# A fused attention, mixing and expert kernel on one core: a longer TensorE loop, an earlier up step, and keys stored once

### Which function is being tuned?

```python
# 1. attention in chunks of 32, each with 8 memory keys and a context of 16 left, 8 right
for c in range(nc):
    k_full = np.concatenate([mem_k, k[:, :, l_start:r_end]], axis=2)
    v_full = np.concatenate([mem_v, v[:, :, l_start:r_end]], axis=2)
    scores = scale * np.matmul(q_c, k_full.transpose(0, 1, 3, 2))
    a = np.exp(scores - np.max(scores, axis=-1, keepdims=True))
    a = a / (np.sum(a, axis=-1, keepdims=True) + 1e-09)
    out[:, :, c_start:c_end] = np.matmul(a, v_full)
# 2. mixing with the position before, up, relu squared, down, gate
xk = mu_k * x + (1.0 - mu_k) * x_prev          # x_prev: x of the position before
xr = mu_r * x + (1.0 - mu_r) * x_prev
k = np.maximum(xk @ w_k, 0.0)                  # 512 -> 1024 (the "up" step)
v = k * k @ w_v                                # 1024 -> 512
x = v / (1.0 + np.exp(-(xr @ w_r)))
# 3. one of 8 experts for each position (it may be the one of the position before)
h = np.maximum(x[b, s] @ w1[e], 0.0)
out[b, s] = p[e] * (h @ w2[e])
```

### What was edited?

The keys of a tile are stored once, as a span of 176 for each head; the four chunks read windows of 64 in it that begin at 0, 40, 72 and 112 (the memory keys stand in it three times, and the rows of the values are ordered to match). VectorE's maximum, subtraction, denominator and norm take both banks of PSUM in one instruction each where there were two. TensorE's loop runs from tile 0 to 7: tile 0 transposes a zeroed XN as "tile -1", so the counts of four semaphores shift by one, and TensorE no longer waits for the constants before its first scores. The scores of tiles 10 and 11 go to the banks 2 and 3. The four quarters of the first pair's up step are laid with tiles 8, 9, 10 and 11. There is a third raw buffer for weight chunks, and the chunks and the mixing of the first pair stand at other tiles. The layout on the host changes with it (its code is left out below).

```diff
+WINDOW = (0, 40, 72, 112)
+KSPAN = WINDOW[-1] + KEYS
-QW, KW, VWT = HP * P, HP * CPT * KEYS, HP * CPT * VW
+QW, KW, VWT = HP * P, HP * KSPAN, HP * CPT * VW
-CHUNK_AT = {2: 0, 3: 1, 4: 2, 5: 3, 9: 4, 10: 5}
+CHUNK_AT = {2: 0, 3: 1, 4: 2, 5: 3, 8: 4, 11: 5}
+SCALED_AT, SPLIT_AT = {6: 0, 9: 1}, {7: 0, 10: 1}
+LOOPED = 8
+ONE_PAIR = range(LOOPED + 2, NT)
...
+        RAW.append(place("RAW2", [P, CH1], at=wlo + N1 * CH1 + 2 * XGW + 4))
...
+        PSUM = pb("PSUM", (P, 8 * 512))
+        PS = [PSUM[:, 512 * i:512 * i + 512] for i in range(8)]
+        def both(i, n, width):
+            return PSUM[:, 512 * i:512 * i + 1024].rearrange("p (a m) -> p a m", a=2)[:, :, 0:n * width] \
+                .rearrange("p a (h k) -> p a h k", k=width)
...
         def _(pe):
-            pe.wait_ge(const_in, 48)
-            def scores(t, u, first):
-                pe.wait_ge(const_in, 48)
+            def scores(t, u, first, one_pair=False):
+                at = 2 if one_pair else 2 * u
                 if first:
                     pe.wait_ge(qk_loaded[u], 16)
                 else:
-                    pe.wait_ge(sub_done, t - 1)
+                    pe.wait_ge(sub_done, t if one_pair else t - 1)
...
-                                PS[2 * u + par][CHUNK * c:CHUNK * (c + 1), hp * KEYS:(hp + 1) * KEYS],
-                                q[r, hp, c * CHUNK:(c + 1) * CHUNK], k[r, hp, c, :], start=True, stop=True)
+                                PS[at + par][CHUNK * c:CHUNK * (c + 1), hp * KEYS:(hp + 1) * KEYS],
+                                q[r, hp, c * CHUNK:(c + 1) * CHUNK], k[r, hp, WINDOW[c]:WINDOW[c] + KEYS],
+                                start=True, stop=True)
...
             scores(0, 0, True)
             scores(1, 1, True)
-            attention(0, True)
-            with pe.Fori(1, NPAIR - 2) as g:
-                attention(g, False)
-            probs_transposed(NT - 4, 0, False)
-            scores(NT - 2, 0, False)
-            x_transposed(NT - 5, 1, False)
-            values(NT - 4, 0, False)
-            probs_transposed(NT - 3, 1, False)
-            scores(NT - 1, 1, False)
-            for q, t in ((0, NT - 3), (1, NT - 2), (2, NT - 1)):
-                if q:
-                    probs_transposed(t, t % 2, False)
+            with pe.Fori(0, LOOPED // 2) as g:
+                for u in range(2):
+                    t = 2 * g + u
+                    probs_transposed(t, u)
+                    scores(t + 2, u, False)
+                    x_transposed(t - 1, 1 - u)
+                    values(t, u)
+            for q, t in enumerate(range(LOOPED, NT)):
+                probs_transposed(t, t % 2)
+                if t + 2 < NT:
+                    scores(t + 2, t % 2, False, True)
                 up(0, q, True, (0,))
-                x_transposed(t - 1, (t - 1) % 2, False)
-                values(t, t % 2, False)
+                x_transposed(t - 1, (t - 1) % 2)
+                values(t, t % 2)
                 up(0, q, True, (1,))
-            x_transposed(NT - 1, 1, False)
-            up(0, 3, True)
+            x_transposed(NT - 1, (NT - 1) % 2)
...
 (ScalarE)
                 probs_out(t, u, t < 2)
-                if t >= NT - 2:
-                    relu_square(0, t - (NT - 2), True)
+                if t > LOOPED:
+                    relu_square(0, t - LOOPED - 1, True)
...
-                for q in range(2, 4):
+                if first:
+                    weight_hi(len(CHUNK_AT))
+                for q in range(3 if first else 2, 4):
                     relu_square(g, q, first)
-                    if first:
-                        weight_hi(len(CHUNK_AT) + q - 2)
...
+                if first:
+                    weight_hi(len(CHUNK_AT) + 1)
                 sigmoid(g, 0, first)
...
 (VectorE; the subtraction, the denominator and the norm likewise)
-                for par in range(2):
-                    last = nc.vector.tensor_reduce(
-                        MX[:, u, par * HP:(par + 1) * HP],
-                        PS[2 * u + par][:, 0:HP * KEYS].rearrange("p (h k) -> p h k", k=KEYS),
-                        AX.X, ALU.max)
-                last.then_inc(max_done, 1)
+                nc.vector.tensor_reduce(m, both(at, HP, KEYS), AX.X, ALU.max).then_inc(max_done, 1)
...
 (GpSimd)
             for n in range(N1):
-                if n >= 2:
-                    pool.wait_ge(wlo_done, n - 1)
-                else:
-                    pool.wait_ge(scores_done, n + 2)
-                if n == len(CHUNK_AT):
-                    pool.wait_ge(pv_done, NT - 2)
-                pool.dma_start(RAW[n % 2][:], wmix[:, n * CH1:(n + 1) * CH1]).then_inc(raw_loaded[n % 2], 16)
+                if n >= 3:
+                    pool.wait_ge(wlo_done, n - 2)
+                pool.wait_ge(scores_done, n + 2 if n < N1A else min(n + 5, NT))
+                pool.dma_start(RAW[n % 3][:], wmix[:, n * CH1:(n + 1) * CH1]).then_inc(raw_loaded[n % 3], 16)
```

More of the change, by code:

```diff
@@ L34 @@
 VW = DH + 1
-QW, KW, VWT = HP * P, HP * CPT * KEYS, HP * CPT * VW
+WINDOW = (0, 40, 72, 112)
+KSPAN = WINDOW[-1] + KEYS
+QW, KW, VWT = HP * P, HP * KSPAN, HP * CPT * VW
 QKW = QW + KW
 INW = QKW + VWT
+QKP = 3 * 512
 NPAIR = NT // 2
@@ L54 @@
 C_NF, C_POS, C_EXP, C_SLOT, CW = 508, 520, 584, 648, 816
-CHUNK_AT = {2: 0, 3: 1, 4: 2, 5: 3, 9: 4, 10: 5}
-SLAB = 52800
+CHUNK_AT = {2: 0, 3: 1, 4: 2, 5: 3, 8: 4, 11: 5}
+SCALED_AT, SPLIT_AT = {6: 0, 9: 1}, {7: 0, 10: 1}
+LOOPED = 8
+ONE_PAIR = range(LOOPED + 2, NT)
+SLAB = 52808
 FRESH_AT = -1.5 * 2.0 ** -23
@@ L153, in moe_program @@
         WLO = place("WLO", [P, N1 * CH1], F32R)
-        SB = place("SB", [P, 2 * CH2])
+        SB = place("SB", [P, 2 * XGW + 4 + CH1])
         inner = top[0]
@@ L163, in moe_program @@
         ZR = place("ZR", [P, 2, XGW], at=wlo + N1 * CH1)
-        QK = [place(f"QK{i}", [P, QKW]) for i in range(2)]
+        RAW.append(place("RAW2", [P, CH1], at=wlo + N1 * CH1 + 2 * XGW + 4))
+        QK = [place(f"QK{i}", [P, QKW], at=top[0] + i * QKP) for i in range(2)]
+        top[0] += 2 * QKP
         VV = [place(f"VV{i}", [P, VWT]) for i in range(2)]
@@ L171, in moe_program @@
         assert top[0] <= inner + 2 * W2
-        assert 3 * 512 <= QKW and 2 * 512 <= VWT and 512 <= H * KEYS
-        qk, vv, sx, pr = inner, inner + 2 * QKW, inner + 2 * (QKW + VWT), inner + 2 * (QKW + VWT + H * KEYS)
-        KR = [place(f"KR{i}", [P, 512], at=qk + i * QKW) for i in range(2)]
+        assert QKW <= QKP and 2 * 512 <= VWT and 512 <= H * KEYS
+        qk, vv, sx, pr = inner, inner + 2 * QKP, inner + 2 * (QKP + VWT), inner + 2 * (QKP + VWT + H * KEYS)
+        KR = [place(f"KR{i}", [P, 512], at=qk + i * QKP) for i in range(2)]
         KHI = [place(f"KHI{q}", [P, 2, 256], F32R, at=at)
-               for q, at in enumerate((qk + 512, qk + QKW + 512, sx, pr))]
+               for q, at in enumerate((qk + 512, qk + QKP + 512, sx, pr))]
         KLO = [place(f"KLO{q}", [P, 2, 256], F32R, at=at)
-               for q, at in enumerate((qk + 1024, qk + QKW + 1024, sx + H * KEYS, pr + H * KEYS))]
+               for q, at in enumerate((qk + 1024, qk + QKP + 1024, sx + H * KEYS, pr + H * KEYS))]
         KK = [place(f"KK{q}", [P, 512], at=at)
-              for q, at in enumerate((qk + 1024, qk + QKW + 1024, sx + H * KEYS, pr + H * KEYS))]
+              for q, at in enumerate((qk + 1024, qk + QKP + 1024, sx + H * KEYS, pr + H * KEYS))]
         SG = [place(f"SG{i}", [P, D], at=vv + i * D) for i in range(2)]
@@ L191, in moe_program @@
         XG = nc.dram_tensor("expert_rows", [NE * CAP, XGW], F32, kind="Internal").ap()
-        PS = [pb(f"PS{i}") for i in range(8)]
+        PSUM = pb("PSUM", (P, 8 * 512))
[3 more added lines that the diff above has]
+                .rearrange("p a (h k) -> p a h k", k=width)
         ident = CO[:, C_ID:C_ID + P]
@@ L202, in moe_program @@
         v_loaded = [sem(f"v_loaded{i}") for i in range(2)]
-        raw_loaded = [sem(f"raw_loaded{i}") for i in range(2)]
+        raw_loaded = [sem(f"raw_loaded{i}") for i in range(3)]
         setup_done = sem("setup_done")
@@ L347, in _ @@
             sp.wait_ge(pv_done, NT)
-            sp.wait_ge(xt_done, NT)
+            sp.wait_ge(xt_done, NT + 1)
             sp.wait_ge(wlo_done, N1)
@@ L400, in scores @@
                 q = QK[u][:, 0:QW].rearrange("p (h n) -> p h n", h=HP)
-                k = QK[u][:, QW:QW + KW].rearrange("p (h c n) -> p h c n", h=HP, c=CPT)
+                k = QK[u][:, QW:QW + KW].rearrange("p (h n) -> p h n", h=HP)
                 for hp in range(HP):
@@ L406, in scores, with probs_transposed @@
                             last = nc.tensor.matmul(
-                                PS[2 * u + par][CHUNK * c:CHUNK * (c + 1), hp * KEYS:(hp + 1) * KEYS],
-                                q[r, hp, c * CHUNK:(c + 1) * CHUNK], k[r, hp, c, :], start=True, stop=True)
+                                PS[at + par][CHUNK * c:CHUNK * (c + 1), hp * KEYS:(hp + 1) * KEYS],
```

(134 more changed lines are left out.)

2 lines of the change are left out of this document (added).

### What did one profiled run look like?

How to read it: one execution, slowest core, us unless ns; L and a number is a source line. 1 busy time by engine, 2 the same in 40 slices (tenths; PEclk the granted TensorE clock), 3 DMA queues, 4 the chain that set the end, 5 groups by cost and what they waited for, 6 DMA issues and landing times.

```text
span 462.4 us, 9958 instructions
## 1 busy us (share of the span) xinstructions
PE 425.8 (92%) x3732; PEld 357.2 (77%) x3732; DVE 290.0 (63%) x684; ACT 219.5 (47%) x327; POOL 50.8 (11%) x70
## 2 busy tenths in 40 slices
PE   2777799999899999999999999999999999999991
PEld 2555698798798988989976888888888888888780
DVE  3567886775686668767695737515622393837951
ACT  2346487635346255372491137326522463738730
POOL 0000000000110101002002211111111111101010
PEclk9988899999999999999999999999999999999997
DMA  8889652599990640901451287713911274765610
GB/s 305 341 313 396 259 169 88 183 405 405 357 363 7 244 166 16 394 1 51 171 210 61 80 334 244 263 45 95 323 62 45 71 232 183 202 234 186 218 29 13
DMA packets 25028, 89.76 MB, mean 194 GB/s; under 512 B 3294, under 2 KB 3422, under 8 KB 24992
## 3 DMA queue, kind: packets, MB, share of 16 engines
q1 hardware_dynamic: 19344, 73.23, 43.2%
q0 software_dynamic: 5360, 16.04, 11.0%
q10 hardware_dynamic: 288, 0.02, 0.0%
HBM read 57.70 MB, written 32.62 MB: 195 GB/s over the span
## 4 chain that ended last, share of the span: by engine, by line
PE 71%; DVE 10%; DMA 9%; issue 4%; ACT 3%; POOL 0%; DVEq 0%; SPq 0%; ACTq 0%; POOLq 0%
PE PS L619 18%; PE PS L636 17%; PE PS L461 11%; PE PS L528 10%; PE PS L511 4%; PE PS L627 3%; DMA RAW<-wmix 2%; DVE EL L1176 2%; PE PS L604 1%; DMA VV<-tiles 1%; DMA QK<-tiles 1%; DMA STC<-ST 1%; DMA FL<-AB 1%; PE PS L549 1%; DVE WLO L1002 1%
## 5 line engine op out<-in xcount | busy, mean ns | idle before, releaser
L1176 DVE TENSOR_TENSOR EL<-ERAW,EH 128x1024 fp32r<-128x1024 f32 x56 | 66.4, 1217 | 5.5 <-ACT EH L840 3.6
L840 ACT ACTIVATE EH<-ERAW 128x1024 fp32r<-128x1024 f32 x56 | 57.6, 1056 | 13.4 <-PE PS L636 8.8
L1252 DVE TENSOR_TENSOR HL<-PS,HH 128x512 fp32r<-128x512 f32 x32 | 22.1, 690 | 55.4 <-ACT HH L854 55.4
L461 PE MATMUL PS<-XHI,WHI 128*128 128x256 f32 x192 | 55.4, 289 | 0.0
L461 PE MATMUL PS<-XLO,WHI 128*128 128x256 f32 x192 | 53.9, 281 | 0.0
L461 PE MATMUL PS<-XHI,WLO 128*128 128x256 f32 x192 | 53.9, 281 | 0.0
L619 PE MATMUL PS<-EH,XSL 128*128 128x512 f32 x128 | 51.9, 405 | 0.0
L619 PE MATMUL PS<-EL,XSH 128*128 128x512 f32 x128 | 50.8, 397 | 0.0
L619 PE MATMUL PS<-EH,XSH 128*128 128x512 f32 x128 | 50.7, 396 | 0.0
L636 PE MATMUL PS<-EH,HH 128*128 128x512 f32 x120 | 50.0, 417 | 0.0
L636 PE MATMUL PS<-EL,HH 128*128 128x512 f32 x120 | 47.2, 393 | 0.0
(11 more groups left out here) (164 smaller groups left out, 819.4 us busy)
## 6 DMA issues: line engine op xcount, KB each, us to landing
ERAW<-wexp SPq DMA_DIRECT2D x56, 512.0 KB, 5.5
expert_rows<-ZR SPq DMA_DIRECT2D x6, 4112.0 KB, 16.7
QK<-tiles SPq DMA_DIRECT2D x12, 768.0 KB, 6.9
VV<-tiles SPq DMA_DIRECT2D x12, 520.0 KB, 6.7
RAW<-wmix POOLq DMA_DIRECT2D x10, 512.0 KB, 5.4
XR<-expert_rows POOLq DMA_DIRECT2D x17, 257.0 KB, 3.0
WGB<-wrows SPq DMA_DIRECT2D x9, 256.0 KB, 5.0
CO<-consts SPq DMA_DIRECT2D x1, 344.0 KB, 4.4
```

The costliest lines, as they stand in the source:

```text
L461: last = nc.tensor.matmul(PS[q % 2][:, half * 256:half * 256 + 256], w[:, c:c + P], x[:, k, :], start=n == 0, stop=n == 11)
L840: nc.scalar.activation(expert_part(EH1, EH2, w, c), ERAW[c][:], ACT.Copy).then_inc(ehi_done, 1)
L1176: nc.vector.tensor_tensor(expert_part(EL1, EL2, w, c), ERAW[c][:], expert_part(EH1, EH2, w, c).bitcast(F32), ALU.subtract).then_inc(elo_do ...
L1252: nc.vector.tensor_tensor(HL[:, 4 * part:4 * part + 4, :].rearrange("p k n -> p (k n)"), PS[2 + part][:, :], HH[:, 4 * part:4 * part + 4, ...
```

### How fast was the old version?

| what | value |
|---|---|
| median of 3 runs | 469.5 us (463.55 to 469.72) |
| profiled execution, its own time | 464.0 us |
| its span in the profile | 462.4 us |
| busy: PE, PEld, DVE, ACT, POOL | 425.8, 357.2, 290.0, 219.5, 50.8 us |
| mean granted TensorE clock | 0.984 |
| waits of PE up to 150 us that are longest | for a table (CO) 6.2 us, for QK 4.0 us in 4 waits, for XN 2.6 us in 3, for PTS 2.0 us in 3, for VV 1.1 us |

### What was expected?

Transfers were taken to set the pace for the first 55 us or so. Terms 5.1 + 1 + 1.5 + 1 = 8.6 us, some lost to waits, gave 8.0 us less: 461.5 us, range 454 to 468.

### Did it help?

New time over old: 0.9898, so faster.

| | before | after |
|---|---|---|
| median of 20 runs each | 466.6 us (463.55 to 469.72) | 462.11 us (458.39 to 466.6) |
| profiled execution | 464.0 us | 462.63 us |
| span of the profile | 462.4 us | 461.0 us |
| mean granted clock of the profile | 0.984 | 0.978 |

The ratio is 0.9898, with a 95% interval of 0.9876 to 0.9921. On 466.6 us that is 4.8 us less (3.7 to 5.8), clear of noise and under 2%. With more runs the kernel before has a median of 466.6 us where three had given 469.5 us. Three of the 20 runs of the kernel after, 465.85 to 466.6 us, count as slow and are not in the ratio; with them in it the two medians differ by 4.5 us.

The account below looks back on a forecast made before the run.

Parts of the forecast that it names:

- the verdict under 2%: Whole kernel: a change within 2% was given chance 0.56, faster by over 2% 0.37, slower 0.07.
- 1.97 MB at 388 GB/s is 5.1 us: QK loads of attention: 768 KB becomes 608 KB in 12 blocks, and the bytes saved become 5.1 us.
- "some" loss to waits: Across the engines: some of the 8.6 us sum is lost to waits between engines that transfers hid before; no separate size.
- I count only 1 us: Kernel start: without the wait for constants until 6.1 us, first scores and next QK loads come earlier, 1 us.
- The up step: 1.5 us: First pair's up step: quarter 3 moves between tiles, quarter 0 into tile 8, filling idle time; 1.5 of 3.2 us.
- VectorE and the third buffer: 1 us: VectorE, busy 8.76 us in 10: fewer instructions and a third raw buffer ease it, 1 us.
- The way to the other side: Attention: VectorE and ScalarE set the tile's period; tile 8's late inputs and shared banks make PE wait; 472 us.

### Why was the prediction right in direction and too large in size?

Forecast were 8.0 us less, to 461.5 us; measured were 4.8 us less (ratio 0.9898, 0.9876 to 0.9921), with a median of 462.11 us. The direction, the verdict under 2% and the range hold. That the absolute time comes so close is partly luck: the kernel before, 469.5 us in three runs, is 466.6 us in twenty.

**The main cause: fewer key bytes, worth 2.0 to 2.8 us, together with TensorE's new start and longer loop, worth 3.1 us as long as the bytes are fewer.** Three numbers show it. With the old 768 KB a tile put back alone, the kernel after went from a ratio of 0.9898 to 0.9959, 2.8 us. With the keys stored once as the only change to the kernel before, it was 0.9958, 2.0 us. With the old start and the old loop put back alone, it was 0.9964, 3.1 us. Each of the three is known to about 1.6 us.

**The step that failed: "1.97 MB at 388 GB/s is 5.1 us".** The division is right and its use is not: it takes the transfers as the only pace of the loop because their engines were 0.99 to 1.02 busy. Right behind them stood a round through two engines: maximum and subtraction on VectorE, exponential and a weight chunk's high part on ScalarE, its low part on VectorE, then the next tile. It took 4.32 us a tile before and 4.20 after, bytes or no bytes (4.2 us also with the old bytes back). When the bytes went, the loop ran into it. The traces show the place: VectorE's maximum comes 1.84 us earlier at tile 2, and 2.92 us earlier at tile 5, than in the same kernel with the old bytes put back, and then stays 2.92 us ahead, tile after tile. The saved bytes of the later tiles gave nothing. With VectorE's low part moved to the next tile the round fell to 3.5 us, but then a weight chunk's 7.56 us of landing took the lead back, and the ratio was again 0.9898 (0.986 to 0.9936). An estimate from the rows says how close the two are: a tile with a weight chunk brings 768 + 520 + 512 KB, at 388 GB/s 4.75 us, before, and 608 + 520 + 512 KB, 4.33 us, after; a tile without a chunk 3.4 and 3.0 us. So by this estimate transfers could set the pace only at the start and in the tiles that also load a chunk, and elsewhere the saved 0.42 us a tile was hidden behind a round of 4.2 us, or of 5.3 us where the mixing begins. Relieving the transfers paid about half of its price.

**The lead that was spent before the stage ended.** The kernel after was 7.0 us ahead at the scores of tile 7 and 3.0 us ahead at the first gate step. The prediction expected "some" loss to waits and named none. The trace has a wait of 1.7 us for the first mixed inputs, whose path (scaling on ScalarE, adding on VectorE, split on both) moved forward less than the attention did, 1.1 us for the last copy out of attention, which a quarter of the up step used to cover, and the half clock, below.

**The start: "I count only 1 us".** TensorE did begin 1.4 us sooner (4.8 against 6.2 us), without the wait for the constants, and the prediction gave the longer loop no term at all. What start and loop are worth hangs on the rest: 3.1 us when taken out of the full change, but 0.3 us (ratio 0.9993, 0.9968 to 1.0018), together with the VectorE and buffer changes, when the bytes and the up step were as before. The trace with the old start and loop has 4.0 us of gaps in the middle of like matmuls that end behind a packet of instructions, the kernel after 0.65 us and the kernel before 2.6 us; with the old bytes in the kernel after there is none, but two waits of 1.9 and 2.0 us for QK. That fits a loop that saves TensorE waits for its code, which pay only where no transfer holds it up instead. Start and loop were not run apart.

**The up step: 1.5 us.** With its quarters put back alone the kernel gave 0.9937 (0.9904 to 0.9969) against 0.9898, 1.8 us, with overlapping intervals and no sign in the trace (gate step at 70.10 and 70.28 us, with unequal shares of half clock ahead of it). The size may be right; the runs don't settle it.

**VectorE and the third buffer: 1 us.** VectorE's busy time fell by 2.2 us in all (290.0 to 287.8), but the round only by 0.12 us a tile. Not tested alone.

**The parts don't add up.** Taken back one at a time they cost 0.61%, 0.39% and 0.66%, 1.66% together where the whole is 1.02%; the two put back at once cost 0.95%. The excess of 0.64% may be noise: the intervals of the ratios in it make about 0.7% each way (an estimate). Clearer is one part of it: start and loop are worth 0.66% in the full change and 0.07%, other parts included, when bytes and up step are as before. That has the look of a chain, in which a part shows its worth only while the others keep it from being hidden.

**The way to the other side** had two parts, and both were real. The path through VectorE and ScalarE set the tile's period from tile 4 on, and TensorE waited in program order for tile 8's late inputs, 1.7 us. Together they took from the gain and were too small to turn the result.

### What carries over to other kernels?

A DMA share of 1.00 says that the transfers are full, not that they are alone. Before a byte is turned into time, look for the loop's longest round through the engines and price it: what the bytes can give per tile is the period now less that round, here tenths of a microsecond by the estimate above, and nothing in the tiles that load no weight chunk. When a block of work is moved from behind a stage into it, list what it used to cover at its old place and whether its inputs come early enough at the new one; that both waits, 1.1 and 1.7 us, would come could have been read from the program order. When TensorE stands still in the middle of like matmuls and no releaser is named, look for an instruction packet that ended shortly before the gap did.

### What did the runs show of the hardware?

**Where the half clock falls is worth 2 us.** The granted clock has two levels here, 1.00 and 0.50 (2.4 and 1.2 GHz). In the profile of the kernel after it is 0.50 from about 42 to 52 us, after TensorE had waited in every tile of the loop (6.59 us busy in 10 from 30 to 40 us), and lies on the first up quarter:

```profile
46.00:48.00 2.00, 1.58 (x7) 1.58 (x8) 1.66 (x3) 0.00 (x0) 0.00 (x0) 0.50 0.77 199
48.00:50.00 2.00, 2.00 (x11) 1.80 (x9) 0.00 (x0) 0.00 (x0) 0.00 (x0) 0.50 0.23 92
```

In the profile with VectorE's low part one tile later the drop came earlier, and the same quarter ran at the full clock:

```profile
46.00:48.00 2.00, 1.20 (x10) 1.21 (x11) 1.97 (x3) 0.00 (x0) 0.00 (x0) 1.00 0.96 367
48.00:50.00 2.00, 2.00 (x76) 1.74 (x75) 0.29 (x3) 0.98 (x2) 0.00 (x0) 1.00 0.53 205
```

From the first up matmul to the first gate step it took 68.31 - 46.80 = 21.51 us, and 70.28 - 46.42 = 23.86 us in the kernel after: 2.3 us more for the same instructions, of which about 5.6 us ran at the half clock. With the old bytes back 3.3 us of the up step lay at the half clock, and the same stretch took 72.38 - 49.35 = 23.03 us. A second drop behind the wait of 2.1 us at 116 us hit the down step of the kernel after (12 matmuls in 4.44 us, 2.88 us for as many before). So the two profiles compared here, 1.4 us apart, may well understate a difference that 20 runs put at 4.8 us: the kernel before had its drops in the attention stage and none on an up step. The runs of the kernel after that are in the ratio span 458.39 us at a mean clock of 0.990 to 463.64 us at 0.983; the clock is not all of that. The Trainium skill, "TensorE: Matmul & The Clock Gate", "What's actually happening", has the slow level as the default that activity releases; the rows agree: the drops in the attention stage follow stretches of waiting, and a value between 0.50 and 1.00 stands only for a slice that holds both.

**TensorE stood still for up to 3.1 us in straight code, until a packet of instructions had come.** From 0 to 70 us TensorE's gaps put to "issue" come to 2.5 us in the kernel after, 3.1 before, 4.9 with the old bytes back, 6.1 with bytes and up step back, and 8.6 with the old start and loop. The page has a queue of kind "instruction" (before and after):

```profile
q8 instruction: 20, 0.33, 0.3%
```

```profile
q8 instruction: 18, 0.29, 0.3%
```

The packets are 0.33 MB / 20, about 16 KB each, and the traces hold the time of each. They account for most of these gaps. Seven stand ahead of a whole scores step, and each ends 0.09 us after a QK block has landed; these are waits for a transfer. Twelve, in seven of the eight traces, stand inside a run of like matmuls, and each of them ends 1.30 to 1.46 us after such a packet has:

| kernel | packet, us | TensorE still, us | packet's end to next matmul |
|---|---|---|---|
| before | 22.19 to 23.14 | 22.78 to 24.49 | 1.35 us |
| before | 26.25 to 27.18 | 27.71 to 28.59 | 1.41 us |
| after | 15.02 to 15.98 | 16.66 to 17.31 | 1.33 us |
| old start and loop | 25.83 to 26.86 | 25.06 to 28.18 | 1.32 us |
| keys stored once alone | 50.80 to 52.19 | 51.79 to 53.50 | 1.31 us |

Twelve of twelve at so even a distance leave little else than that these gaps were waits for code, though no view names the engine that a packet is for. They come to 0.65 us in the kernel after, 2.6 before, none with the old bytes back, and 4.0 with the old start and loop. In the kernel after no such packet starts between 20.7 and 45.3 us, while the loop runs; in the kernel before, whose loop begins two tiles later, four come from 16.0 to 32.3 us. What makes a packet late is not shown: the DMA share was 0.94 in the gap of 3.12 us, but 0.60 in that at 52 us. There is one trace of each kernel, so how much the gaps change from run to run is open too. The Trainium skill, "Runtime: NRT & Kernel Launch", "Instruction fetch mechanics", says that the sequencer fetches code in such blocks over a DMA queue of its own and that crossing into the next one is mostly hidden. The blocks agree with the traces; up to 4.0 us of these gaps in 70 us were not hidden.
